# Low sums ahead of low parts in the mix, and a Strassen pair in place of a plain one at the second batch's start

### Which function is being tuned?

```python
x = attn_out                             # (2, 768, 512)
h = xt @ U @ V                           # the mix over tokens, rank 32
u = x + h.transpose(0, 2, 1)
ch = np.maximum(u @ w_ch1, 0.0) @ w_ch2  # 512 -> 2048 -> 512
x = u + ch
...
hidden = np.maximum(x @ w_in, 0.0)       # second layer: conv over tokens, gate, w_out
```

### What was edited?

In the mix, VectorE takes the low sum of round i + 2 before it waits for the rounded tokens of round i. The token differences and the second tile of pair 0 change places around it. Pair 8 becomes a Strassen pair like its neighbours; the token blocks of the second batch are rounded, and their remainders taken, within pair 7, in an order of their own. The additions that take the first batch's totals out of PSUM stand behind pair 8's joins, and pair 9's down rows begin one product later.

```diff
         def plain(q):
-            return q % PAIRS == 0
+            return q == 0
...
-        T_ORDER = ((0, 0), (0, 1), (1, 1), (1, 0))
+        T_ORDER = ((0, 0), (0, 1), (1, 1), (1, 0)), ((1, 1), (0, 0), (0, 1), (1, 0))
...
             def high_T(b, k):
-                i, j = T_ORDER[k]
-                act.wait_ge(T_summed, KT * b + k + 1)
+                i, j = T_ORDER[b][k]
+                act.wait_ge(T_summed, KT * (b + 1) if b else k + 1)
                 if b:
-                    act.wait_ge(product, nth_product(PAIRS * b - 1, 7))
+                    act.wait_ge(product, nth_product(PAIRS * b - 1, 3 + k))
...
+            tile(0, 1)                       # ScalarE, behind the mix
             high_T(0, 0)
             high_T(0, 1)
-            tile(0, 1)
...
                 keep(q, 2)                   # ScalarE, in each Strassen pair
                 high_B(2 * q)
+                if q == PAIRS - 1:
+                    high_T(1, 0)
                 high_joined(q, 1)
+                if q == PAIRS - 1:
+                    high_T(1, 1)
                 if not few:
                     prepare(q + 1, range(3, 4))
                 high_left(q)
+                if q == PAIRS - 1:
+                    high_T(1, 2)
                 if few:
                     prepare(q + 1, range(1, 2))
                 else:
                     prepare(q + 1, range(4, 6))
+                if q == PAIRS - 1:
+                    high_T(1, 3)
                 high_joined(q, 2)
...
             for i in range(NX):              # VectorE, the mix
+                if i + 2 < NX:
+                    sum_low(i + 2)
+                b, c = i // KT, i % KT
                 dve.wait_ge(mix_hi, i + 1)
-                b, c = i // KT, i % KT
                 nc.vector.tensor_tensor(act_lo[:, b, c, :], X_row(b, c), act_hi[:, b, c, :].bitcast(F32),
                                         ALU.subtract).then_inc(mix_lo, 1)
-                if i + 2 < NX:
-                    sum_low(i + 2)
                 if i + 1 == UP_AT:
                     sum_A(1)
                     tile(0, 0)
-                if i + 1 > UP_AT:
-                    sum_T(0, range(i - UP_AT + 1, i - UP_AT + 2))
+                if i + 1 == UP_AT:
+                    sum_T(0, range(1, 2))
+                if i == UP_AT:
+                    sum_T(0, range(2, 3))
...
+            tile(0, 1)                       # VectorE, behind the mix
             low_T(0, 0)
-            tile(0, 1)
...
                 join(q, 1)                   # VectorE, in each Strassen pair
                 low_joined(q, 1)
+                if q == PAIRS - 1:
+                    low_T(1, 0)
+                    low_T(1, 1)
                 low_left(q)
                 join(q, 2)
                 low_joined(q, 2)
+                if q == PAIRS - 1:
+                    low_T(1, 2)
+                    low_T(1, 3)
+                if q == PAIRS:
+                    total_up(0, 2 * q)
...
             for q in range(1, NQ):           # TensorE
-                if plain(q):
-                    for t in range(2):
-                        up(2 * q + t, t, q // PAIRS)
-                        downs(q - 1, KT * t, KT)
-                    continue
-                ahead, lead = 1 if plain(q - 1) and q > 1 else 0, 2 if q == 1 else 0
+                ahead, lead = 2 if q == PAIRS + 1 else 0, 2 if q == 1 else 0
```

More of the change, by code:

```diff
@@ L350, in plain @@
         def plain(q):
-            return q % PAIRS == 0
+            return q == 0
         def plain_before(q):
-            return -(-q // PAIRS)
+            return min(q, 1)
         def nth_product(q, k):
@@ L754, in high_A @@
                     src = raw_A(q, k).rearrange("p a c n -> p (a c) n")
-                    if q:
-                        act.wait_ge(product, nth_product(q - 1, 6 if k else 2))
                 else:
@@ L957, in _ @@
                 few = q + 1 == NQ or plain(q + 1)
-                if plain(q):
[L959 to L966, removed]
-                else:
[L968 to L985, removed]
+                keep(q, 0)
+                high_B(2 * q - 1)
+                prepare(q + 1, range(1))
+                high_joined(q, 0)
+                keep(q, 1)
+                if not few:
+                    prepare(q + 1, range(1, 3))
+                keep(q, 2)
+                high_B(2 * q)
+                if q == PAIRS - 1:
+                    high_T(1, 0)
+                high_joined(q, 1)
+                if q == PAIRS - 1:
+                    high_T(1, 1)
+                if not few:
+                    prepare(q + 1, range(3, 4))
+                high_left(q)
+                if q == PAIRS - 1:
+                    high_T(1, 2)
+                if few:
+                    prepare(q + 1, range(1, 2))
+                else:
+                    prepare(q + 1, range(4, 6))
+                if q == PAIRS - 1:
+                    high_T(1, 3)
+                high_joined(q, 2)
                 if PAIRS + 2 <= q <= PAIRS + 3:
@@ L1375, in _ @@
                 few = q + 1 == NQ or plain(q + 1)
[L1376 to L1379, removed]
+                join(q, 0)
+                if not few:
                     sum_A(q + 1)
[L1381 to L1394, removed]
+                low_joined(q, 0)
+                if q == PAIRS - 2:
+                    sum_T(1)
+                join(q, 1)
+                low_joined(q, 1)
+                if q == PAIRS - 1:
+                    low_T(1, 0)
+                    low_T(1, 1)
+                low_left(q)
+                join(q, 2)
+                low_joined(q, 2)
+                if q == PAIRS - 1:
[3 more added lines that the diff above has]
+                    total_up(0, 2 * q)
             def low_A(e, par):
@@ L1585, in multiply @@
                     pe.wait_ge(what, nth_joined(q, n))
-                if plain(q - 1) and k in (2, 3, 4, 5):
-                    pe.wait_ge(T_lo_done, KT * b + (3, 1, 2, 4)[k - 2])
+                if q in (1, PAIRS) and k in (2, 3, 4, 5):
+                    pe.wait_ge(T_lo_done, KT * b + (k - 1 if b else (3, 1, 2, 4)[k - 2]))
                 for c in range(2):
```

### What did one profiled run look like?

The page is one execution under the profiler, slowest core; times in us unless marked ns, Lnnn a source line. Parts: engine busy times, 40 slices in busy tenths (PEclk is TensorE's granted clock), DMA queues, the critical chain, the costliest instruction groups (busy, mean ns, idle before and its releaser), DMA issues.

```text
span 683.5 us, 13067 instructions
## 1 busy us (share of the span) xinstructions
PE 667.9 (98%) x4330; PEld 619.5 (91%) x4330; DVE 458.9 (67%) x878; ACT 415.5 (61%) x875; POOL 263.6 (39%) x284
## 2 busy tenths in 40 slices
PE   8999999999999999879999999999999999999997
PEld 8899999999999998779999899999999999999996
DVE  6988888888888886585444634534553378867665
ACT  6887877788878786574444334355443346656554
POOL 5654554444455201066455444677754200000000
PEclk9999999999999999999999999999999999999999
DMA  6664455555543330003211221211221112221422
GB/s 158 166 156 119 122 126 129 140 136 137 129 115 93 87 99 32 1 17 107 63 62 64 77 62 62 62 62 63 61 86 54 47 63 62 63 63 62 124 78 93
DMA packets 36239, 59.86 MB, mean 88 GB/s; under 512 B 7968, under 2 KB 14336, under 8 KB 36192
## 3 DMA queue, kind: packets, MB, share of 16 engines
q1 hardware_dynamic: 35968, 59.03, 31.2%
q10 hardware_dynamic: 224, 0.23, 0.1%
HBM read 36.72 MB, written 4.62 MB: 60 GB/s over the span
## 4 chain that ended last, share of the span: by engine, by line
PE 92%; DVE 5%; issue 2%; ACT 1%; POOL 0%; DVEq 0%; ACTq 0%
PE psum L1620 18%; PE psum L1590 14%; PE psum L1555 12%; PE psum L1517 10%; PE psum L1499 10%; PE psum L1487 10%; PE psum L1638 10%; PE psum L1464 3%; PE psum L1526 3%; PE psum L1446 1%; PE psum L1660 1%; ACT act_hi L942 1%; DVE x L1295 1%; DVE probs_T_lo L1300 1%; DVE neg_max L1087 0%
## 5 line engine op out<-in xcount | busy, mean ns | idle before, releaser
L1087 DVE TENSOR_REDUCE neg_max<-psum 128x1 f32<-128x768 f32 x96 | 91.6, 955 | 32.3 <-PE psum L1487 31.6
L1098 DVE TENSOR_TENSOR probs_T_lo<-psum,probs_T_hi 128x384 fp32r<-128x384 f32 x192 | 101.3, 546 | 2.6 <-ACT probs_T_hi L714 2.4
L704 ACT ACTIVATE probs<-psum,neg_max 128x768 f32<-128x768 f32 x96 | 87.8, 914 | 1.2 <-DVE neg_max L1087 1.2
L1499 PE MATMUL psum<-identity,probs 128*128 128x128 f32 x576 | 83.0, 277 | 0.8 <-DVE probs_T_lo L1098 0.7
L714 ACT CAST probs_T_hi<-psum 128x384 fp32r<-128x384 f32 x96 | 45.9, 479 | 48.9 <-PE psum L1499 48.6
L1517 PE MATMUL psum<-probs_T_hi,v_parts 128*128 128x256 f32 x288 | 74.6, 296 | 0.5 <-DVE x L1134 0.5
L637 POOL TENSOR_TENSOR k_B<-rawB,q_B 128x512 fp32r<-128x512 f32 x32 | 41.4, 1294 | 85.4 <-ACT q_B L784 85.3
L1517 PE MATMUL psum<-probs_T_lo,v_parts 128*128 128x256 f32 x288 | 70.5, 281 | 0.0
L1499 PEld LDWEIGHTS psum<-identity,probs 128*128 128x128 f32 x576 | 63.6, 141 | 7.1 <-DVE probs_T_lo L1098 2.6
L1487 PE MATMUL psum<-k_A,q_A 128*128 128x512 f32 x192 | 68.7, 360 | 0.5 <-ACT probs L704 0.5
L1487 PE MATMUL psum<-k_B,q_B 80*128 80x512 f32 x192 | 60.8, 340 | 0.2 <-DVE k_B L1200 0.2
(11 more groups left out here) (214 smaller groups left out, 1843.2 us busy)
## 6 DMA issues: line engine op xcount, KB each, us to landing
rawB<-in_moe_w_ch SPq DMA_DIRECT2D x32, 256.0 KB, 2.6
k_A<-qk_hi SPq DMA_DIRECT2D x30, 192.0 KB, 4.3
rawA<-in_moe_w_ch SPq DMA_DIRECT2D x16, 256.0 KB, 3.0
qk_raw<-in_moe_w_ch SPq DMA_DIRECT2D x16, 256.0 KB, 3.4
rawA<-in_moe_w_in SPq DMA_DIRECT2D x16, 256.0 KB, 3.1
rawB<-in_moe_w_out SPq DMA_DIRECT2D x16, 256.0 KB, 2.7
qk_raw<-in_q SPq DMA_DIRECT2D x16, 192.0 KB, 3.3
v_raw<-in_v SPq DMA_DIRECT2D x16, 192.0 KB, 2.4
```

Source lines behind the costliest of these rows:

```text
L704: nc.scalar.activation(probs[s][:], psum[:, s * 2 * BANK:s * 2 * BANK + S], ACT.Exp, bias=neg_max[:, i % 4:i % 4 + 1], scale=1.0, accum_ou ...
L1087: nc.vector.tensor_reduce(neg_max[:, i % 4:i % 4 + 1], psum[:, s:s + S], AX.X, ALU.max, negate=True).then_inc(maxed, 1)
L1098: nc.vector.tensor_tensor(lo[:, t0:t1, cols], bank(b, (t1 - t0) * P).rearrange("p (t n) -> p t n", n=P), hi[:, t0:t1, cols].bitcast(F32), ...
L1499: last = nc.tensor.transpose(psum[:, at:at + P], probs[i % 2][:, t * P:(t + 1) * P], identity[:])
```

### What were the times without the change?

| what | value |
|---|---|
| median of three runs | 686.34 us |
| profiled execution, its own time | 685.39 us |
| span of its profile | 683.5 us |
| PE busy | 667.9 us (98%) |
| DVE, ACT, POOL busy | 458.9, 415.5, 263.6 us |
| granted TensorE clock over the span | 0.999 |

### Faster or slower?

Faster: a run takes 0.61% less time than it did.

The changed kernel takes 682.42 us (median of five runs, 680.32 to 683.85), the kernel before beside it 686.34 us: a ratio of 0.9939, 95% interval 0.9919 to 0.9959. The profiled execution took 683.85 us, with a span of 682.0 us. The forecast was 681.6 us, between 680.3 and 683.5.

A forecast was written before the change was run, and what follows sets the result against it. The prediction took TensorE, busy for 98% of the span, to bound the kernel. Its terms, 3.3 (mix) + 0.7 (pair 1) + 1.0 (pair 8) - 0.3 (charge) = 4.7 us, gave 681.6 us, between 680.3 and 683.5.

The forecast's parts named there:

- the term of the mix: In the mix: with the low sum first, TensorE's 4.1 us of waits for low parts should go, gaining 3.3 us.
- The reordering behind the mix: At pair 1's start: of TensorE's 2.1 us wait for the second tile's low part, 0.7 us was counted as gain.
- The Strassen pair: In pair 8: two plain tiles, 8.34 us, become seven products, 7.32 us, taking 1.0 us off the path.
- The charge of 0.3 us: In pair 9: four total additions end about when the fourth product wants the first join; 0.3 us charged as loss.

### Why was the prediction right, and where it was off?

**The outcome.** The change made the kernel faster by 3.9 us (682.42 against 686.34 us), close to the forecast of 681.6 us. The main cause is the order of VectorE in the mix. With nothing but the low sum moved ahead of the wait for the rounded tokens, the kernel before went to 681.35 us, its mix from 17.72 to 12.61 us, the very length that it has in the full change. A round fell from 3.11 to 2.09 us, and TensorE's 4.1 us of waits for the low parts left the list. The median of the full change is no lower than that of this one move, though from the mix's first product on its two profiles take 408.7 and 408.1 us against 409.8: what it gained behind the mix is smaller than the spread ahead of it.

**How near, and why.** From the mix on, the two profiles of the changed kernel gained 5.95 and 6.6 us, where the sum forecast 4.7. The start, which the sum had left out, took 4.45 us of that back in the first profile and 0.18 us in the second. So the mechanism of the main term was right, but that the sum came within 0.8 us of the median is in part luck: the term of the mix was 1.8 us too small, and the start stood against it.

**The mix's term was too small.** The prediction took the wait off the round, 3.12 - 0.82 = 2.3 us, and left out one of five pieces: 3.3 us. It measured 5.1. All five pieces went, and a round gave back 1.02 us and not 0.82. The profile counts a wait from the end of the matmuls ahead of it: the six ahead of the turn of the low parts take 0.98 us to their end, and the turn came 0.82 us behind that, 1.80 us behind their start. Without the wait the turn starts 0.82 us behind their start, while by the profile the last of them is still under way.

**The reordering behind the mix was the step that failed.** The prediction gave pair 1 a gain of 0.7 us, since the second tile of pair 0 came ahead of a token rounding (it is two of them) and a token remainder. The first wait did fall, from 2.1 to 0.7 us. But the third product waits for ScalarE's copy of the first, and the copy stands behind the fourth token rounding, which waits for the fourth token difference on VectorE. Counted from the mix's first product, that difference starts 5.47 us earlier, of which 5.11 us are the mix: the reordering moved it by 0.36 us. The prediction had said itself that it moves little, but still counted 0.7 us. So the wait at the third product grew from 0.8 to 1.9 us. In the first profile the granted clock fell to 0.60 and 0.54 behind it for about 4 us, and pairs 0 to 7 took 0.49 us longer than before; in a second profile of the same program the clock stayed at 1.00, and they took 0.25 us less. With the copy alone put ahead of the rounding the stretch grew to 125.9 us, as 2.7 us of waiting came back at the down rows, whose weight remainder stood last in GpSimd's row, and the clock fell behind this wait too (0.69 and 0.50). With that remainder moved up too it fell to 123.2 us, and the kernel took 679.75 us. So pair 1 is held by a row of chains on three engines, nearly as long as one another.

**The Strassen pair came out as summed.** Seven products for two tiles: 8.34 - 7.32 = 1.0 us forecast, 16.75 to 15.76 us measured, and 15.75 us with this part of the change alone. The four roundings and remainders hid in pair 7, where VectorE was busy for 7.8 and ScalarE for 9.2 of 15.76 us; no wait was recorded. The charge of 0.3 us for the totals ahead of pair 9's join shows as one product of 1.29 us among 1.05, right behind VectorE's join (it ended at 430.81 us, the product started at 430.96), but the stretch from pair 9 to the end was 0.3 us shorter, not longer.

**What the sum left out: the start.** In the first profile the changed kernel reached the mix 4.45 us later than the kernel before. The first low rows took 4.61 us to land, not 2.6, and the clock averaged 0.66 from 10 to 20 us. The stretches add up: 683.5 + 4.45 - 5.11 + 0.49 - 0.99 - 0.34 = 682.0 us. The delay is not the change's work in any one place: the same program, run again, reached the mix at 269.05 us and took 678.89 us, and the kernel before, unaltered, spread from 685.80 to 690.51 us over 31 runs. In the eight profiles of all the kernels here the first low rows took 2.6 or 2.7 us four times and 4.2 to 4.6 us four times, and the changed program shows both. A late start accounts for the first profile; it would account as well for a median that gained 3.9 us, less than either profile gained from the mix on, but the other runs behind the median left no trace that shows it. Whether late starts are also more frequent with the changed program is open: its ten runs have a median of 682.57 us, 3.7 above the lowest, the 31 of the kernel before one of 686.54 us, 0.7 above the lowest, and nothing here separates chance from a cause.

### What carries over to other kernels?

In a loop over several engines, look at what an in-order engine does ahead of the work that the busiest one waits for: here one reduction, put ahead of a wait that it didn't need, was worth 5.1 us, and the reordering right behind it 0.25 us at best. When a wait is taken off the start of a stage, follow the next two or three consumers and the place of each one's producer in its engine's order; where several chains are nearly as long, moving one gives back its wait at the next. Compare kernels by stretches between fixed points of the trace when an early stage, untouched by the change, varies by more than the parts that are to be told apart.

### What did the runs show of the hardware?

The same program behind the same wait (1.87 and 1.84 us in pair 1) had its clock lowered in one execution and not in the other, and a wait of 2.1 us in the kernel before left it at 1.00. The Trainium skill says in "TensorE: Matmul & The Clock Gate", What's actually happening, that at a kernel's start the number of matmuls at the lower clock varies from run to run of one kernel. The two profiles show a variation of this kind in the middle of a kernel, of which that passage does not speak: 0.60 and 0.54 in one, 1.00 in the other.

GpSimd's remainder of a block of 256 elements took 0.72 us where it began while VectorE was idle and 1.45 us beside VectorE's token operations, and beside GpSimd's remainders a token difference of VectorE took 2.04 us, 0.95 elsewhere. The Trainium skill says in "SBUF — State Buffer", Who interferes with whom, that a VectorE instruction with two SBUF inputs contends with a GpSimd instruction that reads SBUF; the trace agrees, with these doubled times on both sides.
